# Block sums of the values made by TensorE instead of loaded and added, in a windowed attention ahead of two expert layers

### What does this kernel compute?

```python
# attention: B, H, S, D = 2, 8, 768, 64; block 32, window 16
k_sum = k.reshape(B, H, nb, block, D).max(axis=3)
v_sum = v.reshape(B, H, nb, block, D).mean(axis=3)
scores_l = scale * q @ k.T            # kept only where |i - j| < window
scores_s = scale * q @ k_sum.T + log(block)
a = softmax(concat([scores_l masked, scores_s]))
x = a @ concat([v, v_sum])            # rows (b, s), columns (h, d): 1536 x 512
# routed experts: E = 8, F = 1024, one expert a token
x = gate[:, None] * (relu(x @ w1[e]) @ w2[e])
# dense layer: 512 -> 2048 -> 512
h = relu(x @ w_in); out = (h * h) @ w_out
```

### Which lines change?

All loads of `v_blk`, the trees of additions, `mean_rows` and the transfers to it and from it go. Instead TensorE takes each of the 24 (group, head) value tiles of a pair (96 rows by 64) as weights and multiplies it with `sel`, two columns of ones and zeros that pick the two blocks of the group. This gives the sums with the head dimension down the partitions. VectorE copies them to `sum_t`, TensorE turns them with one matmul against the identity (`lay_means`), ScalarE places them into `v_win` (six groups for pair 0, else one), and GpSimd spreads them to the other groups.

The near part of a tile is now 96 whole rows, loaded by one transfer a head in place of three, into four rotating slots. The keys and queries of the first four pairs are loaded with six neighbouring rows to a partition, and regrouped by a copy (VectorE and ScalarE for pair 0, GpSimd for pairs 1 to 3), and their turned columns are written with a stride of six. The order of the first pair's work and of the transfers is new, stores of `x` stand between the loads, and the third piece of the first expert's weights waits until the rows are gathered, not only until their gather is issued.

```diff
+PAD = WIN
+NEAR = QS + 2 * PAD
+SUM0 = NEAR
+RAW = 4
+VSLOTS = 4
...
+        ps_sums_t = psum[:, 6, GT * 2 * VW:GT * 2 * VW + NSUM]
+
+        def ps_means(pair):
+            return psum[:, 6 if pair == 0 else 4, GT * P:GT * P + 2 * D]
...
+        q_rows = q.rearrange("b h (p j) d -> p (b h) (j d)", p=P)
+        k_rows = k.rearrange("b h (p j) d -> p (b h) (j d)", p=P)
+        q_tiles = q.rearrange("b h (j p) d -> p (b h) j d", p=P)
+        k_tiles = k.rearrange("b h (j p) d -> p (b h) j d", p=P)
+
+        def v_windows(head, row, rows, sub0, subs):
+
+            return bass.AP(v.tensor, v.offset + (head * S + sub0 * QS + row - PAD) * D,
+                           [[D, rows], [QS * D, subs], [1, D]])
...
-            def load_qk(pair):
+            def load_raw(pair):
+
                 par = pair % 2
-                for dst, src, loaded, turned in ((k_side, k_heads, k_loaded, 2), (q_side, q_heads, q_loaded, 3)):
-                    if pair >= 2:
-                        sp.wait_ge(qk_filled, 3 * (pair - 2) + turned)
+                for dst, src, loaded, copied, copied_pool in (
+                    (k_raw, k_rows, k_loaded, k_regrouped, k_regrouped_pool),
+                    (q_raw, q_rows, q_loaded, q_regrouped, q_regrouped_pool),
+                ):
+                    if pair == 2:
+                        sp.wait_ge(copied, 1)
+                    elif pair > 2:
+                        sp.wait_ge(copied_pool, pair - 2)
+                    sp.dma_start(dst[par][:, :, :, :].rearrange("p h j d -> p h (j d)"),
+                                 src[:, 2 * pair:2 * pair + 2, :]).then_inc(loaded[par], 16)
+
...
 
-            def load_near(it, par, free=False):
-
-                if not free:
-                    sp.wait_ge(pv_done, 2 * (2 * it + par) - 2)
-                slot = v_slot(it, par)
+            def load_windows(pair):
+
+                slot = pair % VSLOTS
+                if pair >= VSLOTS:
+                    sp.wait_ge(pv_done, 2 * (pair - VSLOTS) + 2)
                 dst = v_win[slot]
                 for hh in range(2):
-                    src = v_heads[:, bass.ds(4 * it + 2 * par + hh, 1), :, :]
-                    sp.dma_start(dst[PAD:PAD + QS, :, hh, 0:D], src[:, 0, :, :]).then_inc(v_loaded[slot], 16)
-                    sp.dma_start(dst[0:PAD, 1:SUBS, hh, 0:D], src[QS - PAD:QS, 0, 0:SUBS - 1, :])\
-                      .then_inc(v_loaded[slot], 16)
-                    sp.dma_start(dst[PAD + QS:NEAR, 0:SUBS - 1, hh, 0:D], src[0:PAD, 0, 1:SUBS, :])\
-                      .then_inc(v_loaded[slot], 16)
-
-            def load_means(it, par):
-
-                slot = v_slot(it, par)
-                if it > 0:
-                    sp.dma_start(v_win[slot][SUM0:COLS, 0, :, 0:D], mean_heads[:, 4 * it + 2 * par:4 * it + 2 * par + 2, :])\
-                      .then_inc(means_loaded[slot], 16)
-                    return
-                for hh in range(2):
-                    mean = mean_heads[:, bass.ds(4 * it + 2 * par + hh, 1), :]
-                    sp.dma_start(v_win[slot][SUM0:COLS, :, hh, 0:D], mean.broadcast_to([NSUM, SUBS, D]))\
-                      .then_inc(v_loaded[slot], 16)
-
-            load_qk(0)
-            sp.dma_start(emb_sb[:, :], emb).then_inc(emb_loaded, 16)
-            sp.dma_start(v_blk[:, 0, :], v_blocks[:, 0, :]).then_inc(vb_loaded[0], 16)
-            sp.dma_start(tau_sb[:, 0:1], tau.broadcast_to([P, 1])).then_inc(tau_loaded, 16)
-            sp.wait_ge(zeros_made, 1)
-            load_near(0, 0, free=True)
-            load_qk(1)
-            sp.wait_ge(zeros_made, 2)
-            load_near(0, 1, free=True)
-            sp.wait_ge(mean_made, 1)
-            sp.dma_start(mean_dram[0:P, :], v_mean[:, 0, :]).then_inc(means_stored[0], 16)
-            sp.dma_start(v_blk[:, 1, :], v_blocks[:, 1, :]).then_inc(vb_loaded[1], 16)
-            sp.wait_ge(means_stored[0], 16)
-            load_means(0, 0)
-            load_means(0, 1)
-            load_qk(2)
-            sp.dma_start(v_blk[:, 2, :], v_blocks[:, 2, :]).then_inc(vb_loaded[2], 16)
-            load_qk(3)
-            sp.wait_ge(late_zeros_made, 1)
-            sp.wait_ge(means_stored[1], 16)
-            for it in range(1, PAIRS // 2 - 1):
-                for par in range(2):
-                    load_near(it, par)
-                    if it == 1 and par == 1:
-                        sp.wait_ge(means_stored[2], 16)
-                    load_means(it, par)
-                    load_qk(2 * it + 2 + par)
-            for par in range(2):
-                load_near(PAIRS // 2 - 1, par, free=True)
-                load_means(PAIRS // 2 - 1, par)
+                    head = 2 * pair + hh
...
+                    else:
+                        sp.dma_start(dst[0:NEAR, :, hh, 0:D], v_windows(head, 0, NEAR, 0, SUBS))\
+                          .then_inc(v_loaded[slot], 16)
...
+            load_raw(0)
+            load_raw(1)
+            load_windows(0)
+            load_raw(2)
+            sp.dma_start(tau_sb[:, 0:1], tau.broadcast_to([P, 1])).then_inc(tau_loaded, 16)
+            load_windows(1)
+            load_raw(3)
+            load_windows(2)
+            load_windows(3)
+            load_turned(4)
+            load_windows(4)
+            store_x(0)
...
+            for pr in range(3, PAIRS - 2):
+                store_x(pr)
...
                     if first and c == PIECES // 2:
-                        sp.wait_ge(gather_issued, 1)
+                        sp.wait_ge(gathered, 32)
                     elif first and c == PIECES:
                         store_x(PAIRS - 2)
-                        sp.wait_ge(gathered, 32)
...
-            pool.wait_ge(vb_loaded[0], 16)
-            pool.wait_ge(consts_made, 1)
-            at = BLOCK * D // 2
-            width = at // 2
-            while width >= D:
-                last = pool.tensor_tensor(v_blk[:, 0, at:at + width], v_blk[:, 0, at:at + width],
-                                          v_blk[:, 0, at + width:at + 2 * width], ALU.add)
-                if width > D:
-                    after(last)
-                width //= 2
-            last.then_inc(half_summed, 1)
-            pool.wait_ge(half_summed, 1)
-
...
...
-            for c in (1, 2):
-                pool.wait_ge(vb_loaded[c], 16)
-                width = BLOCK * D // 2
-                while width > D:
-                    after(pool.tensor_tensor(v_blk[:, c, 0:width], v_blk[:, c, 0:width],
-                                             v_blk[:, c, width:2 * width], ALU.add))
-                    width //= 2
-                after(pool.tensor_tensor(v_mean[:, c, :], v_blk[:, c, 0:D], v_blk[:, c, D:2 * D], ALU.add))
-                pool.dma_start(mean_dram[c * P:(c + 1) * P, :], v_mean[:, c, :]).then_inc(means_stored[c], 16)
-
+            def regroup(pair):
+
+                par = pair % 2
+                for side, raw, loaded, regrouped, turned in (
+                    (k_side, k_raw, k_loaded, k_regrouped_pool, 2), (q_side, q_raw, q_loaded, q_regrouped_pool, 3),
+                ):
+                    pool.wait_ge(loaded[par], 16 * (pair // 2 + 1))
+                    if pair >= 2:
+                        pool.wait_ge(qk_filled, 3 * (pair - 2) + turned)
+                    end_waits()
+                    pool.tensor_copy(side[par][:, :, :, :].rearrange("p j h d -> p h j d"), raw[par][:, :, :, :])\
+                        .then_inc(regrouped, 1)
+                    pool.wait_ge(regrouped, pair)
+                    end_waits()
+
+            def spread(pair):
+
+                at = v_win[pair % VSLOTS]
+                done = SUBS // 2 if pair == 0 else 1
+                pool.wait_ge(means_placed, pair + 1)
+                end_waits()
+                pool.tensor_copy(at[SUM0:COLS, done:SUBS, :, 0:D],
+                                 at[SUM0:COLS, 0:1, :, 0:D].broadcast_to([NSUM, SUBS - done, 2, D]))\
+                    .then_inc(means_spread, 1)
+                pool.wait_ge(means_spread, pair + 1)
+                end_waits()
+
+            regroup(1)
+            after(pool.memset(sum_t[:, :], 0.0))
+            after(pool.memset(sel[:, :], 1.0))
+            after(pool.affine_select(out=sel[:, :], in_=sel[:, :], compare_op=ALU.is_ge, fill=0.0, base=-PAD,
+                                     pattern=[[-BLOCK, 2]], channel_multiplier=1))
+            pool.affine_select(out=sel[:, :], in_=sel[:, :], compare_op=ALU.is_ge, fill=0.0, base=PAD + BLOCK - 1,
+                               pattern=[[BLOCK, 2]], channel_multiplier=-1).then_inc(sel_made, 1)
...
+            regroup(2)
+            spread(0)
+            regroup(3)
+            spread(1)
+            spread(2)
+            spread(3)
+            for pair in range(4, PAIRS):
+                spread(pair)
...
-                pe.wait_ge(kmax_made, pair + 1)
+                pe.wait_ge(qk_moved_dve, pair + 1)
...
+                pe.wait_ge(kmax_made, pair + 1)
+                for t in range(GT):
...
```

(288 more changed lines are left out.)

105 lines of the change are left out of this document (56 added, 49 removed).

### What does the profiler show before the change?

The page is one execution under the profiler, slowest core; times in us unless marked ns, Lnnn a source line. Parts: engine busy times, 40 slices in busy tenths (PEclk is TensorE's granted clock), DMA queues, the critical chain, the costliest instruction groups (busy, mean ns, idle before and its releaser), DMA issues.

```text
span 539.4 us, 9586 instructions
## 1 busy us (share of the span) xinstructions
PE 513.6 (95%) x3866; PEld 441.3 (82%) x3866; DVE 263.7 (49%) x434; ACT 221.2 (41%) x405; POOL 88.9 (16%) x123
## 2 busy tenths in 40 slices
PE   6599997799999999999999999999999999999997
PEld 5478876688998989999888888888888888888885
DVE  4457868668675866647762222243222234222222
ACT  3347655565676664545552222143222233222221
POOL 5563112112553022361010000000000000000000
PEclk8779999999999999999999999999999999999999
DMA  9988878895779858678410000130000012000002
GB/s 207 209 198 181 161 161 263 278 374 186 274 239 354 290 154 298 211 287 274 156 40 0 1 0 1 32 125 0 1 0 1 2 39 79 0 1 0 1 0 78
DMA packets 83393, 69.53 MB, mean 129 GB/s; under 512 B 47344, under 2 KB 67824, under 8 KB 82968
## 3 DMA queue, kind: packets, MB, share of 16 engines
q1 hardware_dynamic: 79896, 57.36, 36.2%
q0 software_dynamic: 3456, 11.60, 6.2%
HBM read 58.88 MB, written 10.06 MB: 128 GB/s over the span
## 4 chain that ended last, share of the span: by engine, by line
PE 85%; DMA 5%; DVE 3%; SPq 3%; issue 1%; POOL 1%; ACT 1%; DVEq 0%; POOLq 0%
PE psum L933 26%; PE psum L935 26%; PE psum L934 25%; DMA x_rows_sb<-x_rows,gather_tab 1%; DMA mean_rows<-v_mean 1%; SPq L376 1%; PE psum L781 1%; PE psum L927 1%; PE psum L719 1%; PE psum L1036 1%; DMA v_blk<-in_v 1%; PE psum L761 1%; POOL v_blk L581 1%; DMA k_side<-in_k 1%; PE psum L741 1%
## 5 line engine op out<-in xcount | busy, mean ns | idle before, releaser
L1747 DVE TENSOR_TENSOR h_sq<-h_relu 128x512 f32<-128x512 f32 x48 | 33.2, 692 | 140.2 <-ACT h_relu L1315 140.2
L1315 ACT ACTIVATE h_relu<-psum 128x512 f32<-128x512 f32 x48 | 28.7, 597 | 145.8 <-PE psum L935 145.8
L933 PE MATMUL psum<-wb_hi,h_hi 128*128 128x512 f32 x208 | 82.5, 397 | 0.1
L935 PE MATMUL psum<-wb_hi,h_lo 128*128 128x512 f32 x208 | 81.1, 390 | 0.0
L934 PE MATMUL psum<-wb_lo,h_hi 128*128 128x512 f32 x208 | 81.0, 389 | 0.0
L933 PE MATMUL psum<-x_hi,win_hi 128*128 128x512 f32 x192 | 74.9, 390 | 0.0
L935 PE MATMUL psum<-x_hi,win_lo 128*128 128x512 f32 x192 | 74.8, 389 | 0.0
L934 PE MATMUL psum<-x_lo,win_hi 128*128 128x512 f32 x192 | 74.7, 389 | 0.0
L933 PE MATMUL psum<-x_hi,wa_hi 128*128 128x256 f32 x224 | 63.8, 285 | 0.4 <-DVE x_lo L1651 0.4
L934 PE MATMUL psum<-x_lo,wa_hi 128*128 128x256 f32 x224 | 63.4, 283 | 0.0
L935 PE MATMUL psum<-x_hi,wa_lo 128*128 128x256 f32 x224 | 63.4, 283 | 0.0
(11 more groups left out here) (209 smaller groups left out, 844.4 us busy)
## 6 DMA issues: line engine op xcount, KB each, us to landing
w_raw<-in_moe_w SPq DMA_DIRECT2D x56, 512.0 KB, 5.9
win_raw<-in_moe_w_in POOLq DMA_DIRECT2D x8, 512.0 KB, 6.8
w_raw<-in_moe_w_out SPq DMA_DIRECT2D x8, 512.0 KB, 4.1
k_side<-in_k SPq DMA_DIRECT2D x16, 192.0 KB, 3.6
q_side<-in_q SPq DMA_DIRECT2D x16, 192.0 KB, 4.7
v_blk<-in_v SPq DMA_DIRECT2D x3, 1024.0 KB, 6.6
v_win<-in_v SPq DMA_DIRECT2D x16, 192.0 KB, 3.4
x_rows<-x_all SPq DMA_DIRECT2D x8, 384.0 KB, 6.0
```

Source lines behind the costliest of these rows:

```text
L933: pe.matmul(o, l_hi, r_hi, start=start, stop=False)
L935: return pe.matmul(o, l_lo, r_hi, start=False, stop=stop)
L1315: act.activation(h_relu[f % 2][:, :], ps_h2[:, f % 2, :], ACT.Relu).then_inc(relu_made, 1)
L1747: dve.tensor_tensor(h_sq[f % 2][:, :], h_relu[f % 2][:, :], h_relu[f % 2][:, :], ALU.mult)\
```

### What were the times without the change?

| | |
|---|---|
| median of 3 runs | 542.72 us (540.4 to 543.08) |
| profiled execution | 541.23 us, span 539.4 us |
| TensorE busy | 513.6 us, 95% of the span |
| VectorE, ScalarE, GpSimd busy | 263.7, 221.2, 88.9 us |
| chain that ended last, by engine | PE 85%, DMA 5%, DVE 3%, SyncE's queue 3% |
| moved by DMA | 69.53 MB, 83393 packets, 47344 of them under 512 B |
| three loads of `v_blk` | 1024.0 KB each, 6.6 us to landing |

### Did it help?

Slower: a run takes 1.0% more time than it did.

The kernel got slower, by about 1%: it takes 1.0102 times as long as the kernel before (95% interval 1.0061 to 1.0142), and in a second set of runs 1.0099 times (1.0061 to 1.0137). The medians are 553.43 us (547.54 to 562.77) against 542.73 us, and in the second set 549.85 us (547.69 to 550.95) against 543.94 us. All ratios leave out the slow runs, which are 557.32 and 562.77 us (granted clock 0.972 and 0.957) here and 558.22 us (0.969) in one of the experiments. The profiled execution took 549.55 us with a span of 547.7 us, 8.3 us more than before.

What follows compares the result with a forecast made beforehand. TensorE was taken to bound the kernel almost everywhere except head and gather. Head -9, gather -2 and new work +6.6 us (1.1 us for six pairs) gave about -4.5 us: 538 us, range 531 to 545 us.

Steps and rivals of the forecast that it cites:

- The bound: Steady attention: TensorE is busy 9.74 of 10 us at full clock, so six pairs pay new work in full.
- The head: Start of the kernel: most of 7.4 us of waits and about 2 us from the clock return, 9 us earlier.
- the price of the new matmuls: TensorE, each pair: 24 small matmuls, with weight loads like the value matmuls' 0.85 us, cost 0.6 to 0.85 us.
- what the chain costs: Each pair: the turning matmul costs about 0.15 us, one more wait for ScalarE's placing may add 0.2 us.
- The gather: Gather takes 7.02 us, TensorE waits 3.0 us; with weights held back behind it, it should win about 2 us.
- The other side: Head gains only 3 us, new work costs 1.3 us a pair: about 547 us; slower by over 0.5%: chance 0.18.

### Why was the prediction wrong?

**The main cause.** The block sums cost TensorE more than the repaired head gives back. Pair 1 begins 7.6 us earlier than in the kernel before, but in the steady part a pair grew from 8.12 to 10.32 us, so the next four pairs lost 8.5 us, at full clock. With a single sum matmul in place of 24 a pair took 9.03 us, and with no sums, turning or placing from pair 2 on 8.03 us. So about 1.4 us a pair are the sums and 0.9 us the chain that lays them out. The kernel without them reached the token slots of the first batch at 78.98 us, the kernel before at 88.48 us, and the changed kernel at 94.23 and 96.86 us in two traces. With the 24 matmuls put into the kernel before, for six pairs and with nobody waiting for their result, it took 7.6 us more (551.68 against 544.07 us).

**The bound was named rightly.** The prediction said that TensorE is full in the steady pairs and that new work there is paid in full. The six sets put into the kernel before took 8.5 us of TensorE, and the time grew by 7.6 us.

**The head: the size came near, one term was left out.** It was put at 9 us, from 7.4 us of waits for keys and queries and about 2 us from an earlier rise of the clock. Measured: pair 1 begins 7.6 us earlier (27.76 against 35.38 us), the waits for transfers are gone, and in 20 to 30 us the clock is 1.00 in place of 0.67. But the new work of pairs 0 and 1 lies in the head, and the sum counted it for six pairs only. Two sets of sums and two turning matmuls are 3.5 us by the 1.42 and 0.34 us of the steady pairs, an estimate; so by this estimate the loads and the order alone gave some 11 us, and that the total came near is in part luck.

**The failed step: the price of the new matmuls.** The prediction said that the 24 sum matmuls have as many weight loads as the value matmuls, "which take 0.85 us for 24", and so cost 0.6 to 0.85 us.
**The failed step behind it: what the chain costs.** One more wait for the placing was put at 0.2 us. In the steady pairs it is 0.3 us against the kernel before (0.56 against 0.26 us of idle), and the cut transpose group adds 0.14 us. In the routing stretch, where the tokens are sorted while TensorE works on the last pairs, it is far more, and the prediction had no term for it. The copy that feeds the turning matmul takes 0.17 us and stands behind VectorE's whole routing, and TensorE idles 2.04 us for it in the midst of a group. In the second trace the clock falls right behind this wait, and the next scores take 1.92 us in place of 1.06 us. From logits to slots the kernel without sums took 19.57 us, with one sum matmul 24.55 us, with all of them 25.61 us. So with next to no sums made, the chain, its wait and the lower clock behind it cost 5 us there, where the prediction had 1.1 us a pair for everything. All in all, 6.6 us were forecast for six pairs, and 15.25 us were measured between the kernel without sums and the changed one at the slots.

**The gather: a gain that went nowhere.** The gather was to win about 2 us. It did fall from 7.02 to 4.00 us, but this was paid with later weights. In one trace TensorE came to the rows after they were there and then waited 1.3 us for `logit_t`, in the other 4.0 us. With the weights let go early again that wait left, the gather took 7.25 us with a wait of 3.6 us, and the time stood at 1.0117 times the kernel before (1.0066 to 1.0169), against 1.0099 times (1.0061 to 1.0137) with the weights held back.

**The other side.** The strongest way to a slower kernel had 1.3 us a pair, 3 us for the head and nothing for the gather, about 547 us. The time came near it by another way: the head gained 7.6 us, and a pair cost 2.2 us.

**What stays open.** How much of the loss is the clock. The kernel before keeps full clock from 34 to 530 us in its trace. The changed kernel is below it from 76 to 86 and from 94 to 102 us in one trace, from 90 to 94 and from 114 to 122 us in the other. By the mean clock of the stretches (0.84 and 0.93 from logits to slots, then 0.93 and 0.90 up to 130 us) this is at most some 7 and 5 us of TensorE's time, an estimate; the loss up to the logits has none of it. Some of these stretches begin right behind a wait of 2 to 4 us, that of 76 us has none before it, and the kernel before has a wait of 3.0 us for its gather and stays at full clock. The kernel before with the sum matmuls added has low stretches too. Whether the two-column matmuls, the waits beside them or chance bring them wasn't settled.

### What carries over to other kernels?

Work moved from idle engines and queues to the engine that is full has to be dearer where it was than where it goes; here 3.4 MB less in the queues, a new order of the loads and lighter work on GpSimd bought 7.6 us in the head, and the block sums of six pairs cost 15.25 us up to the slots. And a result that passes TensorE, VectorE, TensorE, ScalarE should not lie in the middle of TensorE's order where the engine between has a long chain of its own: a copy of 0.17 us held it for 2 us.

### What did the runs show of the hardware?

A matmul with only two streamed columns was not cheap: 48 records took 1.42 us, 29.6 ns each, against 35 ns for a value record with 65 columns (24 in 0.85 us). The column count hardly mattered at this size. The Trainium skill, TensorE: Matmul & The Clock Gate, section "Wait — 56ns, not 53.3ns?", says that start-to-start never falls below about 25 ns however few the columns; the 29.6 ns here lie just above that.

Weight loads of 64 columns by 96 rows are recorded with 138 ns, and those of 120 columns for the turned probabilities also with 138 ns, but their starts are 30 ns and 133 ns apart (48 in 1.42 us, six in 0.80 us). So the recorded length of a load is no price either. The Trainium skill, same page, section "LDWEIGHTS (loading the stationary operand)", puts the load in proportion to its columns; the recorded lengths here don't follow that, and the measurement decides.

Ten equal transposes with the same weights took 1.18 us, 0.12 us each. Six transposes of different tiles of `x_all` took 0.71 us, also 0.12 us each, and six of the probabilities 0.80 us, 0.13 us each.
